# A transformer-like chain of three stages: batch 0's prologue is put in another order, with other PSUM banks, and its values are loaded later

### What does this kernel compute?

```python
# attention inside chunks of 64 positions; q, k, v: (8, 8, 576, 64)
scores = scale * np.matmul(q_c, k_c.transpose(0, 1, 2, 4, 3))
scores = scores - np.max(scores, axis=-1, keepdims=True)
attn = np.exp(scores)
attn = attn / (np.sum(attn, axis=-1, keepdims=True) + 1e-09)
x = np.matmul(attn, v_c)                       # then to (8, 576, 512)
# token mixing, then channel mixing; w_tok1 (576, 256), w_tok2 (256, 576), w_ch1 (512, 1536), w_ch2 (1536, 512)
h = np.maximum(x.transpose(0, 2, 1) @ w_tok1, 0.0) @ w_tok2
u = x + h.transpose(0, 2, 1)
x2 = u + np.maximum(u @ w_ch1, 0.0) @ w_ch2
# gated unit; w_in (512, 1024), w_spatial (576, 576), w_out (512, 512)
h = np.maximum(x2 @ w_in, 0.0)
u, v = h[..., :512], h[..., 512:]
v_n = (v - mean(v)) / np.sqrt(var(v) + 1e-06)
out = (u * (np.einsum('ts,bsd->btd', w_spatial, v_n) + b_spatial[None, :, None])) @ w_out
```

### What was edited?

- GpSimd, which issues the loads of batch 0's values, waits before tiles 0 and 2 for the queries and keys of tiles 1 and 3 to have landed.
- TensorE's, ScalarE's and VectorE's lists for the prologue are put in another order: SH.2 and SH.3 stand ahead of NO.2, PT.0 and PT.1 next to each other, MP.0 behind PT.3, XT.2 ahead of M.0; TW.0 stands behind PT.2 and EX.1 ahead of TQ.3.
- The jobs get other PSUM banks. SC.3 now has banks 2 and 3 and PT.2 bank 3, which are the ones MP writes, so MP.0 also waits for SH.3 and for PT.2's copy.

```diff
-    PRO_PE = jobs(0, "TK.0 TQ.0 SC.0 TQ.1 TK.1 SC.1 TK.2 TQ.2 SC.2 PT.0 TQ.3 PV.0 TK.3 PT.1 SC.3 TQ.4 TK.4 PT.2 SC.4 "
-                     "PV.1 PV.2 MP.0 PT.3 MP.1 PV.3 PT.4 MP.2 PV.4 MP.3 M.0 M.1 XT.0 XT.1 UA.0 UA.1 XT.2 XT.3 UA.2 UA.3")
+    PRO_PE = jobs(0, "TK.0 TQ.0 SC.0 TQ.1 TK.1 SC.1 TK.2 TQ.2 SC.2 TQ.3 TK.3 PT.0 PT.1 SC.3 PV.0 PV.1 TQ.4 TK.4 SC.4 PT.2 "
+                     "PV.2 PT.3 MP.0 PV.3 PT.4 MP.1 PV.4 MP.2 MP.3 XT.2 M.0 M.1 XT.0 XT.1 UA.0 UA.1 XT.3 UA.2 UA.3")
     PRO = [job for job in PRO_PE if job[0] not in ("MP", "XT")]
-    PRO_ACT = jobs(0, "TK.0 TQ.0 TQ.1 TK.1 TK.2 EX.0 TQ.2 EX.1 PT.0 TQ.3 PV.0 EX.2 TK.3 PT.1 TW.0 TQ.4 TK.4 PT.2 TW.1 "
-                      "EX.3 PV.1 PV.2 EX.4 PT.3 PT.4 PV.3 TW.2 PV.4 CW.0 M.0 M.1 CW.1 UA.0 UA.1 CW.2 UA.2 UA.3 CW.3")
-    PRO_DVE = jobs(0, "SH.0 SH.1 NO.0 NO.1 SH.2 PV.0 NO.2 SH.3 SH.4 NO.3 PV.1 PV.2 NO.4 PV.3 PV.4 "
+    PRO_ACT = jobs(0, "TK.0 TQ.0 TQ.1 TK.1 EX.0 TK.2 TQ.2 EX.1 TQ.3 TK.3 PT.0 PT.1 EX.2 PV.0 PV.1 EX.3 TQ.4 TK.4 PT.2 TW.0 "
+                      "EX.4 PV.2 TW.1 PT.3 TW.2 PV.3 PT.4 PV.4 CW.0 M.0 M.1 CW.1 UA.0 UA.1 CW.2 UA.2 UA.3 CW.3")
+    PRO_DVE = jobs(0, "SH.0 SH.1 NO.0 NO.1 SH.2 SH.3 NO.2 PV.0 SH.4 NO.3 PV.1 NO.4 PV.2 PV.3 PV.4 "
                       "M.0 M.1 UA.0 UA.1 UA.2 UA.3")
...
-    for kind, firsts in (("TQ", (6, 7, 1, 0, 5)), ("TK", (7, 0, 5, 5, 4)), ("PT", (6, 4, 1, 4, 4)), ("UA", (6, 0, 7, 5))):
+    for kind, firsts in (("TQ", (6, 7, 0, 1, 5)), ("TK", (7, 0, 1, 0, 4)), ("PT", (6, 7, 3, 4, 5)), ("UA", (6, 0, 7, 5))):
...
-    for kind, firsts in (("SC", (4, 6, 4, 6, 4)), ("PV", (6, 0, 6, 0, 4))):
+    for kind, firsts in (("SC", (4, 6, 4, 2, 4)), ("PV", (0, 6, 0, 6, 4))):
...
-            return side[:, :, :] if a == 0 else acc[:, a - 4:a - 2, :]
+            if a < 4:
+                return side[:, :, :] if a == 0 else hid[:, :, :]
+            return acc[:, a - 4:a - 2, :]
...
             for t in range(NT):
+                if t % 2 == 0 and t < KS:
+                    pool.wait_ge(q_first[t + 1], DMA)
+                    pool.wait_ge(k_first[t + 1], DMA)
                 load_v(0, t, v_first)
...
                     if t == 0:
                         pe.wait_ge(wlo, 2)
+                        pe.wait_ge(shifted, 4)
+                        pe.wait_ge(p_t_ready, 3)
```

### What did one profiled run look like?

How to read it: one execution, slowest core, us unless ns; L and a number is a source line. 1 busy time by engine, 2 the same in 40 slices (tenths; PEclk the granted TensorE clock), 3 DMA queues, 4 the chain that set the end, 5 groups by cost and what they waited for, 6 DMA issues and landing times.

```text
span 1211.4 us, 20301 instructions
## 1 busy us (share of the span) xinstructions
PE 1190.9 (98%) x7898; PEld 1017.2 (84%) x7898; DVE 604.3 (50%) x1272; ACT 316.6 (26%) x615; POOL 300.2 (25%) x415
## 2 busy tenths in 40 slices
PE   6999999999999999999999999999999999999998
PEld 5877877788888888888888888889989988998997
DVE  5364463763754754746643251165634643562552
ACT  5442111121220221221221121134323332442422
POOL 4572143451542441632603051040000000000000
PEclk9999999999999999999999999999999999999999
DMA  9563153563563552643601811211110210201001
GB/s 235 121 127 69 48 118 73 124 146 69 113 138 90 124 119 67 155 98 81 154 11 44 194 38 35 77 37 53 62 44 1 79 70 9 79 36 44 1 10 70
DMA packets 260767, 98.79 MB, mean 82 GB/s; under 512 B 227968, under 2 KB 238208, under 8 KB 260672
## 3 DMA queue, kind: packets, MB, share of 16 engines
q1 hardware_dynamic: 195104, 66.49, 22.4%
q0 software_dynamic: 12192, 24.99, 7.4%
q10 hardware_dynamic: 53376, 6.02, 3.5%
HBM read 64.36 MB, written 33.03 MB: 80 GB/s over the span
## 4 chain that ended last, share of the span: by engine, by line
PE 96%; DVE 1%; ACT 1%; issue 0%; DMA 0%; ACTq 0%; POOL 0%; SPq 0%; DVEq 0%
PE acc L1520 24%; PE hid L1505 24%; PE acc L1368 16%; PE hid L1368 9%; PE side L1368 9%; PE side L1417 3%; PE side L1377 3%; PE side L1469 2%; PE side L1453 1%; PE hid L1377 1%; PE side L1410 1%; PE side L1396 0%; DMA k_pro<-in_k 0%; PE acc L1442 0%; PE side L1382 0%
## 5 line engine op out<-in xcount | busy, mean ns | idle before, releaser
L1122 DVE SCALAR_TENSOR_TENSOR hidl<-hid,hidh 128x512 fp32r<-128x512 f32 x108 | 74.2, 687 | 199.6 <-ACT hidh L899 199.6
L1520 PE MATMUL acc<-hidh,w2h 128*128 128x512 f32 x432 | 170.7, 395 | 0.1
L1520 PE MATMUL acc<-hidh,w2l 128*128 128x512 f32 x432 | 168.3, 390 | 0.0
L1520 PE MATMUL acc<-hidl,w2h 128*128 128x512 f32 x432 | 168.3, 390 | 0.0
L899 ACT ACTIVATE hidh<-hid 128x512 fp32r<-128x512 f32 x108 | 64.6, 598 | 368.2 <-PE hid L1505 365.5
L1505 PE MATMUL hid<-uh_a,w1h 128*128 128x512 f32 x240 | 95.0, 396 | 2.2 <-DVE ul_a L1119 2.2
L1520 PEld LDWEIGHTS acc<-hidh,w2h 128*128 128x128 f32 x432 | 81.1, 188 | 18.1 <-DVE hidl L1122 0.8
L1520 PEld LDWEIGHTS acc<-hidh,w2l 128*128 128x128 f32 x432 | 81.1, 188 | 17.1
L1520 PEld LDWEIGHTS acc<-hidl,w2h 128*128 128x128 f32 x432 | 81.1, 188 | 16.2
L1505 PE MATMUL hid<-uh_a,w1l 128*128 128x512 f32 x240 | 93.6, 390 | 0.0
L1505 PE MATMUL hid<-ul_a,w1h 128*128 128x512 f32 x240 | 93.5, 389 | 0.0
(11 more groups left out here) (317 smaller groups left out, 2687.0 us busy)
## 6 DMA issues: line engine op xcount, KB each, us to landing
x2l_raw<-x_scratch SPq DMA_DIRECT2D x32, 256.0 KB, 4.9
out<-out_tile SPq DMA_DIRECT2D x32, 256.0 KB, 2.0
vn<-in_v POOLq DMA_DIRECT2D x126, 64.0 KB, 2.5
kn<-in_k SPq DMA_DIRECT2D x448, 16.0 KB, 2.1
p_scratch<-prob POOLq DMA_DIRECT2D x24, 256.0 KB, 2.8
prob<-p_scratch POOLq DMA_DIRECT2D x96, 64.0 KB, 2.7
u_scratch<-x_nat SPq DMA_DIRECT2D x24, 256.0 KB, 2.1
qn<-in_q ACTq DMA_DIRECT2D x324, 16.0 KB, 2.2
```

The lines of the kernel that those rows point to most:

```text
L1122: return nc.vector.scalar_tensor_tensor(lo, src, 0.0, hi.bitcast(F32), op0=ALU.max, op1=ALU.subtract)
L1520: last = nc.tensor.matmul(acc[:, c, :], w, x, start=(f == 0 and e == 0), stop=(f == KF - 1 and e == len(ops) - 1))
```

### How fast was the old version?

| | before |
|---|---|
| median time | 1212.78 us |
| profiled execution, own time | 1213.17 us |
| its span in the trace | 1211.4 us |
| PE busy | 1190.9 us (98%) |
| DVE busy | 604.3 us (50%) |
| ACT busy | 316.6 us (26%) |
| POOL busy | 300.2 us (25%) |
| chain that ended last, PE's share | 96% |
| first block matmul (L1505) starts at | 45.40 us |
| PE busy from 0 to 10 us | 3.75 us |
| PE busy from 10 to 20 us | 7.80 us |
| PE busy from 20 to 27 us | 5.57 us |
| PE busy from 27 to 36.6 us | 9.54 us |

### What was predicted before the run?

It took the first block matmul's start, set by GpSimd's low part of the token weights ahead of MP.0, as the bound; +2.5 - 0.6 - 0.3 = about +1.6 us gave 1214.3 us, between 1211.0 and 1216.5.

### What happened to the run time?

Run time went up by 0.72%.

The changed kernel takes 1222.04 us (median of 4 runs, 1220.52 to 1224.93) against 1212.95 us (4 runs, 1212.44 to 1213.66) before: ratio 1.0072, 95% interval 1.0059 to 1.0086. It is slower by about 9 us, all of it made in the first 100 us. The forecast was 1214.3 us, at most 1216.5.

A forecast was written before the change was run, and what follows sets the result against it.

The forecast's parts named there:

- The direction of the sum: Prologue up to the first block matmul: +2.5 - 0.6 - 0.3 = about +1.6 us, slower.
- the change acts almost only up to the first block matmul: Whole kernel: from the first block matmul on TensorE sets the time, so the result is the shift of that start.
- Holding the values back: Start of the prologue: first keys may land 0.2 to 0.4 us earlier, moving the whole chain; booked as -0.3 us.
- Tile 2's probabilities: Prologue: estimated finished at about 24 us, against 23.83 us before, being now behind two shifts instead of one.
- The outcome held most likely: Total time: within 0.2% of the kernel before, chance 0.62.
- the token weights were to be 2.5 us late: Ahead of MP.0: high part near 25.4 us instead of 22.8, MP.0 near 29.5 instead of 27.
- PT.2's copy at about 25 us: ScalarE in the prologue: PT.2's copy, behind SC.4, at about 25 us, against 24.64 before.
- the thin stretch ahead of MP.0: TensorE ahead of MP.0: the thinner stretch might cost its pace; no size given.
- PT.3 is now done ahead of MP.0: TensorE's prologue list: PT.3's 0.58 us is given back, booked as -0.6 us.
- VectorE's last probabilities come about 1 us earlier: VectorE in the prologue: about 1 us earlier, but buys nothing because TensorE is packed then.
- Apart from small interplay later: After the first block matmul: only small interplay beyond the shift of that start; no size given.

### Why was the prediction wrong?

**What was right.** The direction of the sum, and the reading that the change acts almost only up to the first block matmul. Holding the values back was forecast to land the first keys 0.2 to 0.4 us earlier: it was 0.3 (3.90 instead of 4.19 us). That is worth nothing measurable: the loads' change alone gave a ratio of 0.9992 (0.998 to 1.0003). Tile 2's probabilities were forecast at about 24 us and came at 24.26. The outcome held most likely, within 0.2% of before, did not come: it is 0.7% slower.

**The main cause.** The new order lets the first token product (MP.0) start 6.7 us later, at 33.72 instead of 27.06 us, and the first block matmul moves with it from 45.56 to 52.94 us. MP.0 stands behind two things that came almost together: the token weights' low parts, ready at 33.42 instead of 26.91 us, and PT.3, the turning of tile 3's probabilities, at 32.98 us. Both follow from the scores of tile 4 (SC.4, at 26.13 instead of 24.61 us) and from PT.2, the turning of tile 2's probabilities (27.18 instead of 23.97 us), which came behind a halt of TensorE and at half clock: ScalarE makes the weights' high parts behind PT.2's copy, and VectorE normalises tile 3 behind tile 4's shift, which needs both. From 20 to 34 us TensorE is busy 7.7 us instead of 12.5 us, at a mean granted clock of 0.64 instead of 1.00. That the order and banks do it, and not the loads, is shown: with the values loaded early again in the new order the kernel took 1222.0 us, with the loads alone in the old order 1213.6. What each part below costs by itself is read from single traces and is shown less well.

**The step that failed: the token weights were to be 2.5 us late, and were 6.5.** The sum had PT.2's copy at about 25 us and the high part of the token weights, which ScalarE makes behind it, near 25.4. They came at 28.33 and 28.81 us. PT.2 stands on TensorE behind SC.4, the scores of tile 4, and these came at 26.13 us. Three delays lie on this way, and the sum had none of them: TensorE stood still for 1.95 us in the middle of PV.1; ScalarE then had four jobs to do (PV.1's copy, EX.3 and the copies of tile 4's queries and keys, 24.33 to 25.99 us) before SC.4 could start; and from SC.4's start to PT.2's copy it took 2.20 us at half clock, against 1.30 where the clock was full. Without halt and half clock the estimate would have held: with 64 semaphore increments at the head of TensorE's list, which make it start 6 us late and leave no halt, PT.2's copy came 19.5 us after the first matmul, against 19.1 before and 23.1 in the changed kernel, and the weights were 2.8 us late.

**The halt.** The old order had jobs that wait between the jobs of 16 and 32 short matmuls; the new one puts SC.3, PV.0 and PV.1 back to back. TensorE ran SC.3, PV.0 and 13 matmuls of PV.1 in 1.6 us and then stopped. Shifting its instructions by 64 waits at the head of its list moved this halt 15 matmuls earlier, into PV.0, so it belongs to the instruction stream: TensorE goes on 2.7 to 2.9 us after a 16 KB instruction packet. The kernel before reached the same place 1.0 us after that point (an estimate from these times) and never showed the limit there. The Trainium skill, "Runtime: NRT & Kernel Launch", section "Instruction fetch mechanics", says that instructions come in 16 KiB blocks and that crossing one is mostly hidden. The packet's 16 KB agree; "hidden" held at this place before and does not hold here. The halt alone is not the whole cause: with the values loaded early in the new order TensorE waited for keys instead, had no halt, and the kernel took as long.

**The half clock was a remark, and needed a price.** The prediction named it as a risk of the thin stretch ahead of MP.0. From just behind the halt until about 37.6 us the granted clock was 0.50: a mean of 0.64 over the 14 us from 20 us on means 10.1 us at half, and 3.6 more follow. The scores of tile 4 took 1.12 instead of 0.7 us, and MP.0's six matmuls 2.56 us instead of 1.6. With 64 waits ahead of TensorE's list and matmuls that compute nothing put into its gaps the clock was full from 28 us on, and from MP.0's start to the first block matmul it took 17.2 us, against 19.06 in the changed kernel.

**What the late weights collide with was not seen.** GpSimd's 2.34 us subtraction now runs while VectorE multiplies tile 3's probabilities: that instruction took 2.69 us instead of 0.69, and PT.3 waits for it. The Trainium skill, "SBUF — State Buffer", "Who interferes with whom", says that a VectorE tensor_tensor with both inputs in SBUF contends with GpSimd's reads, and that the one that issues second is blocked; the trace agrees, as GpSimd started 0.2 us ahead, at 29.94 us, and VectorE was done 0.6 us after it. With the high parts moved earlier, and the channel weights' loads held in both kernels, the multiplication took 0.69 us and MP.0 started at 31.59 instead of 32.71 us; the kernel took 1220.14 instead of 1221.79 us, with ranges that overlap. The collision alone cannot have cost the changed kernel much: without it PT.3 comes 2 us earlier, but the weights only 0.5 us (GpSimd's short subtraction took 1.18 instead of 0.73 us), so MP.0 would still have waited until about 33 us, an estimate from these rows. The trace before had a warning of the same size, outside the prologue: a VectorE instruction on 8 columns that lasted 2.32 us at 76.09 us, beside GpSimd's 2.38 us one at 76.00.

**"PT.3 is now done ahead of MP.0" was booked as a gain of 0.6 us.** It is a link. MP.0 doesn't need tile 3's probabilities, but behind PT.3 in the list it waits for tile 3's probabilities. With the high parts moved earlier the weights were ready at 27.9 us, and it still started at 31.6 us, right behind PT.3 at 30.9. In the kernel before MP.0 started at 27.06 us, ahead of PT.3, which then came at 28.64. Moving MP.0 back ahead of PT.3 was not tried, so what this link costs is argued and not shown; in the changed kernel itself the weights would have held MP.0 almost as long. "VectorE's last probabilities come about 1 us earlier" failed as well: tile 4's were done at 35.2 instead of 31.4 us, as its scores waited behind the halt.

**"Apart from small interplay later" hid 1.6 us.** In the first block TensorE waits for VectorE, which normalises a tile's probabilities and then still reads the bank that they are turned into, 2.07 us instead of 1.45, and then the clock is half for 3.4 us (a mean of 0.83 over the 10 us from 85 us on). The kernel before had the same gap, a little shorter, at full clock.

The parts do not add up exactly: a halt's end, a clock and a held instruction shift against one another. Without the halt, though after a start 6 us late, the prologue was 3.5 us shorter (44.17 instead of 47.66 us); with the early weights on top another 1.55 (42.62), against 39.98 us before. No variant of the new order came within 6 us of the kernel before in total time. What sets the moment of the instruction packet stays open: holding 2 MB of loads back moved it by 0.65 us and did not change the halt's length, with the DMA engines as full as before.

### What carries over to other kernels?

When short matmuls are packed together, count instructions as well as microseconds: a list that used to wait between jobs may have hidden the supply of instructions. When one job sets the start of the rest, follow each thing that it waits for back on its own, as two of them can come together and removing one then gives little. After a reorder, ask of each job what it now stands behind and not only what it waits for, and put every long GpSimd instruction that reads SBUF beside what VectorE does at that moment. A gap on TensorE in a prologue is paid twice when the granted clock falls after it, so a forecast of a thinner stretch needs that price in its sum.

### What did the runs show that was not expected?

- 64 semaphore increments at the head of TensorE's list put its first matmul at 11.3 us instead of 5.3; 64 waits on a semaphore that had come cost nothing there, and moved the halt by only 15 matmuls.
- TensorE's matmuls reach their fast pace at different times in runs of the same opening: its second scores took 1.14 us in one of the kernels with 64 waits ahead and 0.69 us in the two others, all at 11.6 to 11.7 us. The profile's granted clock reads 1.00 there either way.
- The kernel before also has stops for which the trace shows no releaser: 1.26 us at 177.6 us and 1.27 us at 191.7 us, both right ahead of a job of 64x64 matmuls.
